# Low parts of one stage in three tiles instead of four, with a sum made by GpSimd

**Profiler page.** One profiled execution on the slowest core, in us unless ns is written; L12 is line 12 of the kernel. 1 busy time (PEld: TensorE's weight loads), 2 busy tenths in 40 slices (PEclk: granted clock), 3 DMA queues, 4 the chain that ended last, 5 costly groups with the idle time before them and its releaser, 6 DMA issues.

```text
span 1022.4 us, 22429 instructions
## 1 busy us (share of the span) xinstructions
PE 1013.1 (99%) x9256; PEld 985.6 (96%) x9256; DVE 809.2 (79%) x961; ACT 803.9 (79%) x931; POOL 186.4 (18%) x139
## 2 busy tenths in 40 slices
PE   9999999999999999999999999999999999999998
PEld 7999999999999999999999999999999999988887
DVE  8979778787988866878798875787788987576766
ACT  7887878888867768888877777878797776788785
POOL 0100014333200001343310000243330000033331
PEclk9999999999999999999999999999999999999999
DMA  6321000001000000000100000000101000000000
GB/s 183 91 66 32 17 1 2 17 17 33 17 16 17 18 1 1 7 12 17 32 17 17 17 18 1 1 17 7 24 19 33 2 1 2 2 1 16 17 7 27
DMA packets 19957, 21.47 MB, mean 21 GB/s; under 512 B 4496, under 2 KB 14736, under 8 KB 19856
## 3 DMA queue, kind: packets, MB, share of 16 engines
q1 hardware_dynamic: 19552, 19.64, 7.3%
q10 hardware_dynamic: 304, 0.40, 0.1%
HBM read 13.74 MB, written 6.29 MB: 20 GB/s over the span
## 4 chain that ended last, share of the span: by engine, by line
PE 89%; DVE 4%; issue 2%; ACT 2%; SPq 1%; DMA 1%; DVEq 0%; ACTq 0%
PE ring L958 45%; PE hid L925 44%; DVE glo L717 1%; DVE tail L776 1%; DVE stg L730 0%; DVE mixa L617 0%; DVE g L730 0%; DMA stg<-w_in 0%; ACT stg L556 0%; ACT ghi L491 0%; ACT g L554 0%; ACT stg L554 0%; DMA tap<-tap_rows 0%; DVE wi L656 0%; DVE mixb L617 0%
## 5 line engine op out<-in xcount | busy, mean ns | idle before, releaser
L925 PE MATMUL hid<-xs,wi 64*128 64x512 f32 x4335 | 865.9, 376 | 2.0 <-DVE wi L649 0.9
L958 PE MATMUL ring<-ghi,wo 64*128 64x512 f32 x3054 | 764.0, 376 | 2.4 <-issue 1.3
L925 PEld LDWEIGHTS hid<-xs,wi 64*128 64x128 f32 x4335 | 700.4, 186 | 15.7 <-issue 2.7
L958 PEld LDWEIGHTS ring<-ghi,wo 64*128 64x128 f32 x3054 | 491.0, 186 | 10.6 <-issue 3.5
L958 PE MATMUL ring<-glo,wo 64*128 64x512 f32 (+1 forms) x1092 | 396.6, 376 | 0.0
L717 DVE TENSOR_TENSOR glo<-g,ghi 128x1024 fp32r<-128x1024 f32 x214 | 261.1, 1220 | 63.9 <-ACT ghi L523 63.6
L397 POOL TENSOR_TENSOR gsum<-glo 128x512 fp32r<-128x512 f32 x124 | 177.6, 1432 | 690.3 <-DVE glo L717 690.3
L958 PEld LDWEIGHTS ring<-glo,wo 64*128 64x128 f32 (+1 forms) x1092 | 203.0, 186 | 2.3
L549 ACT ACTIVATE g<-hid 128x1024 f32<-128x1024 f32 x126 | 128.5, 1020 | 69.3 <-PE hid L925 67.1
L958 PE MATMUL ring<-gsum,wo 64*128 64x512 f32 x472 | 177.5, 376 | 0.0
L523 ACT ACTIVATE ghi<-g 128x1024 fp32r<-128x1024 f32 x127 | 133.6, 1052 | 44.8 <-PE ring L958 44.1
(11 more groups left out here) (79 smaller groups left out, 556.6 us busy)
## 6 DMA issues: line engine op xcount, KB each, us to landing
stg<-w_in SPq DMA_DIRECT2D x16, 256.0 KB, 3.2
outT<-main SPq DMA_DIRECT2D x16, 256.0 KB, 2.0
xa<-x_rows SPq DMA_DIRECT2D x15, 259.0 KB, 3.1
outT<-tail SPq DMA_DIRECT2D x16, 128.0 KB, 2.3
xb<-x_rows SPq DMA_DIRECT2D x30, 65.5 KB, 3.0
stg<-w_out SPq DMA_DIRECT2D x16, 96.0 KB, 2.4
stg<-w_out SPq DMA_DIRECT2D x16, 64.0 KB, 2.2
stg<-w_out SPq DMA_DIRECT2D x16, 32.0 KB, 2.2
```

Of the source, the lines that this page charges most:

```text
L925: return eng.matmul(hidden_part(u, t), wt, in_turn(mv), start=start, stop=stop)
L958: return eng.matmul(to, wo[layer(s)][rows, j, k:k + P], in_turn(tile[rows, v % NG, t * TOK:(t + 1) * TOK]), start=rows != LOW and j == 0 a ...
```

**Starting point.**

| | value |
|---|---|
| median of 3 runs | 1024.32 us (1024.07 to 1024.62) |
| profiled execution: time | 1024.09 us |
| profiled execution: span | 1022.4 us |
| PE busy | 1013.1 us (99%), 9256 matmuls |
| VectorE (DVE) busy | 809.2 us (79%) |
| ScalarE (ACT) busy | 803.9 us (79%) |
| GpSimd (POOL) busy | 186.4 us (18%), 139 instructions |
| granted TensorE clock | 9 (90% or more of full speed) in all 40 slices |
| gate sum on GpSimd, L397 | 124 times, mean 1432 ns, median 1292 ns |
| gate sum on VectorE, L723 | 112 times, mean 692 ns |
| DVE tap of the mix, L617, 128x512 | 95 times, mean 853 ns |

**Computes.**

```python
w = exp(weight - max(weight)); w = w / (sum(w) + 1e-09)        # 8 heads x 7 taps
x = einsum('hk,bskhg->bshg', w, windows_of_7(x_pad))           # 2 x 4096 tokens x 192 channels
h = x @ w_in_1                                                 # 192 -> 2048
x = (h * (1.0 / (1.0 + np.exp(-h)))) @ w_out_1                 # 2048 -> 192
h = x @ w_in_2
out = np.where(h > 0.0, h, np.exp(np.minimum(h, 0.0)) - 1.0) @ w_out_2
```

**Modification.**

`PLAIN`, the first unit whose low parts are summed, goes from 16 to 8, so the units 8 to 15 (stage 1, the second stage, layer one) use the three-bank plan with 9 tiles. Their sums are made by GpSimd, between its differences for layer one and those for layer two. The other sums of layer one stay on VectorE, those of layer two on GpSimd. The wait for the differences of layer one moves from unit 16 to unit 8.

```diff
-    PLAIN = 2 * NPAIR
+    PLAIN = NPAIR
...
-    def sums_before(v, l):
-        return sum(1 for i in range(v) if summed(i) and layer(i // NPAIR) == l)
+
+    def summer(v):
+        return 1 if layer(v // NPAIR) else 2 if v < 2 * NPAIR else 0
+
+    def sums_before(v, by):
+        return sum(1 for i in range(v) if summed(i) and summer(i) == by)
...
-        s_gsum = [sem(f"s_gsum{l}") for l in range(2)]
+        s_gsum = [sem(f"s_gsum{by}") for by in range(3)]
...
-                                  glo[:, u % NG, TOK:2 * TOK].bitcast(F32), ALU.add).then_inc(s_gsum[1], 1)
-
-            for l in range(2):
-                for half in range(2):
-                    differences(l, half)
+                                  glo[:, u % NG, TOK:2 * TOK].bitcast(F32), ALU.add).then_inc(s_gsum[summer(u)], 1)
+
+            for half in range(2):
+                differences(0, half)
             for u in range(NUNIT):
-                if layer(u // NPAIR) and summed(u):
+                if summed(u) and summer(u) == 2:
+                    gate_sum(u)
+            for half in range(2):
+                differences(1, half)
+            for u in range(NUNIT):
+                if summed(u) and summer(u) == 1:
                     gate_sum(u)
...
                 if 0 < u < NUNIT and layer(u // NPAIR) == 0:
                     gate_low(u)
-                    if summed(u):
+                    if summed(u) and summer(u) == 0:
                         gate_sum(u)
...
             def sum_ready(v):
                 s, j = divmod(v, NPAIR)
-                l = layer(s)
-                eng.wait_ge(s_gsum[l], sums_before(v, l) + 1)
+                eng.wait_ge(s_gsum[summer(v)], sums_before(v, summer(v)) + 1)
```

**Outcome.** New time over old: 1.0044, so close to no change.

The changed kernel took 1028.66 us in the median of six runs (1027.19 to 1030.60), the kernel before 1024.32 us. The ratio is 1.0044, with a 95% interval from 1.0033 to 1.0055: 4.3 us slower. The six times lie in three pairs, at 1027.2, 1028.7 and 1030.6 us, with a mean TensorE clock of 0.999 to 1.0, 0.998 and 0.997. The profiled execution, 1030.58 us with a span of 1028.8 us, is one of the slowest pair, so its rows show the whole loss and the median only part of it.

A forecast was written before the change was run, and what follows sets the result against it. TensorE was taken to bound the kernel from 60 to 90 us, busy without a gap. Terms: 1.7 - 0.5 - 0.2 = 1.0 us gained, so 1023.3 us, range 1022.4 to 1024.4 us.

The forecast's parts named there:

- no change by the bound of 0.2%: Whole kernel: saving of 1.7 us is under 0.2% (2.05 us); faster 0.07, within 0.2% 0.89, slower 0.04.
- The chain: At the stage tails: GpSimd's sums slow VectorE's taps, its tail comes later, TensorE waits longer; 0.5 and 0.2 us lost.
- Sixteen matmuls leave the path: TensorE, 60 to 90 us: two matmuls fewer in each of eight units, 16 x 0.105 = 1.7 us saved.
- made in time, as forecast: Units 8 to 15: low parts ready 3 to 4 us before the second product; a GpSimd sum takes 1.3 to 1.4.
- the first tail wait grows "by about 0.5 us": Tail at 55.79: unit 8's sum falls on the taps at 51.58, so TensorE's 0.8 us wait grows about 0.5 us.
- a GpSimd operation beside taps costs VectorE about 0.5 us: VectorE's taps: 1.53 us at 51.58, 1.99 us at 76.18 beside GpSimd's subtractions, so about 0.5 us per operation.
- I take off another 0.2 us: Tail at 88.02: TensorE comes over a microsecond sooner, two more sums delay VectorE; 0.2 us of the gain lost.
- The rival named in the prediction, contention at both stage ends: Both tails delayed a microsecond or more, TensorE waits over 2 us in all, about 1024.8 us; no separate chance given.

**Why the prediction was wrong.**

Forecast was 1023.3 us, no change by the bound of 0.2%; the kernel took 1028.66 us, 4.3 us more than before. The main cause: VectorE, blocked by the sums that GpSimd makes, comes too late to the tail of both stages (the operation with which it empties the last banks of a stage), and TensorE waits 4.4 us there instead of 0.8. The chain was seen, but its prices were far too low, and its last link, the clock, was missing.

**What was right.** Sixteen matmuls leave the path and are worth about 1.7 us: without the sums, and with VectorE's taps (the multiply-add steps of the 7-token mix) moved behind the tails, they brought 1.5 us (1023.08 to 1021.56 us). The sums were also made in time, as forecast: TensorE never waited for one. And the place was right: VectorE's tail, for which TensorE already waited 0.8 us.

**The step that failed first: the first tail wait grows "by about 0.5 us".** It grew by 1.3 us, to 2.1. The forecast took its price, "a GpSimd operation beside taps costs VectorE about 0.5 us", from two taps beside GpSimd's weight subtractions (1.99 against 1.53 us). The same subtractions also stretched VectorE's next operation, from 0.42 to 0.95 us, so the trace before had a price of about 1.0 us. Beside the sum of 128x512 two taps took 2.44 us, 0.91 us more. The other 0.4 us is TensorE itself: four of the 16 matmuls are gone ahead of this tail, so it arrives sooner, which the forecast counted only at the second tail. The same plan without any sum waited 1.2 us here. The eight sums added to the kernel before, with no other change, cost 2.4 us (1026.38 us) and raised the tail waits from 0.8 to 3.0 us in all. With eight GpSimd memsets in their place (1.38 us each, a sum takes 1.73 us beside taps and 1.29 us alone) it stayed at 1023.96 us: a GpSimd operation that only writes does not block VectorE, one that reads SBUF does.

**The step that failed second: "I take off another 0.2 us" for the second tail.** The wait there was 2.3 us. TensorE coming sooner is 0.7 us of it, the wait there of the plan without sums. The rest is VectorE: two sums fell on taps (0.91 us each), and its unbroken work up to the tail grew from 14.5 to 16.3 us. The forecast had noted that VectorE was busy 14.52 of 15 us there, and that should have told that nothing given to it can be absorbed. Even the bare plan, without any sum, brought nothing (1024.13 us): 1.1 us went into the tail waits and 0.5 us into an earlier wait for weights. The ends of the first two stages are set by VectorE, and a shorter TensorE only arrives there sooner. So most of the 1.7 us was not to be had by this change alone.

**The term that was missing: the clock.** After the gaps of 2.1 and 2.3 us the granted clock fell from 2.4 to 1.2 GHz for about 3.6 us each in the profiled execution, with 20 and 17 matmuls where some 34 fit. That costs 1.5 to 1.8 us each time. It does not always happen: the six runs lie at 1027.2 us (mean clock 0.999 to 1.0), 1028.7 (0.998) and 1030.6 (0.997), which fits none, one and two such stretches. With a late tail alone (idle sums on VectorE ahead of it, gap 2.1 us) 3 of 11 executions had the lower mean clock of 0.998, with a gap of 2.7 us 2 of 11; with gaps of 1.7 and 1.3 us none of 11 had it, and of 90 executions of the kernel before none.

**The sum, as measured.** Saved: 1.7 us. Lost: 3.6 us in tail waits (0.8 to 4.4), some 1.6 us for one stretch at half clock in the median run, and 0.6 us in a wait for weights at 24 us, before the place of the change (0.3 to 0.9 us). Together 4.1 us, against 4.3 measured. The waits are those of the profiled execution; for the median run they are taken to be the same. The rival named in the prediction, contention at both stage ends, is what came; its 1024.8 us had the waits at 2 us and no clock.

**What counts is when VectorE arrives, not who makes it late.** With the sums on VectorE itself the kernel took 1028.43 us. With four taps moved behind the two tails (two for each) the changed kernel fell to 1025.06 us at full clock, but still did not win, because the eight sums filled VectorE again (9.84 of 10 us busy before the second tail). Without them it took 1021.56 us.

**What stays open.** How often the clock falls after a gap of about two or three microseconds: by the mean clocks it was 6 stretches in 12 gaps of the changed kernel and 7 in 10 with the sums on VectorE (gaps of 2.6 and 1.9 us), but only 2 or 3 in 11 where one gap was made on purpose. And why the wait for weights at 24 us is 0.6 to 1.0 us in four of the five kernels with the new plan in the whole stage (0.2 in the fifth) and 0 to 0.4 us in the rest, though nothing in TensorE's work differs before it.

**What to carry to other kernels.**

Before work is taken off the busiest engine, look at which engine ends each stage: where another one is full up to that point, the saving turns into a wait, and work whose operations block that engine makes the wait longer. Price contention by all the operations that were stretched, not by the first, and by a neighbour of the same kind and size. Put a gap of two microseconds or more on TensorE down at its length plus a chance of a stretch at half clock. Here the order of VectorE's queue alone was worth 1.0 us: with four taps moved behind the tails the kernel before took 1023.08 us. With the three-tile plan on top, only for the units that VectorE has room for (9 to 13), it took 1022.16 us, 0.19% below the kernel before (interval 0.10% to 0.28%).

**What the runs showed of the hardware that was not expected.**

- A GpSimd sum of two 128x512 tiles (1.29 us alone, 1.73 us here) adds 0.91 us to a pair of 128x512 VectorE taps beside it (1.53 to 2.44 us); a GpSimd memset of 1.38 us adds nothing (1.53 us).
- TensorE's clock can halve for about 3.6 us after a gap of 2.1 us, though the engine had been busy without a break for the 18 us ahead of it. The same kernel does it in some executions and not in others, which gives its times separate groups, 1.4 to 1.9 us apart.
- A wait costs TensorE some 0.2 us more than the idle time that the profile shows for it, because a matmul counts as busy for 0.38 us while a new pair starts every 0.21 us in unbroken work: 81 matmuls in 10 us at 8.93 us busy, against 96 at 10.00, with two gaps between. The count tells the loss.
